# Splitting an expert's second weights: five blocks on ScalarE and VectorE, three on GpSimd

### What is the reference?

```python
def _moe2_ref(x, w_gate, w_output_gate, w1, w2) -> np.ndarray:
    ...
    for e in range(E):                       # E = 8, x: 1792 x 768
        mask = e_idx == e
        ...
        h = np.maximum(x[mask] @ w1[e], 0.0)     # w1[e]: 768 x 1024
        ye = h @ w2[e]                           # w2[e]: 1024 x 768
        out[mask] = gate_w[mask, None] * eom[mask, e, None] * ye
    return out.astype(np.float32)
```

### Which lines change?

VectorE's copies of w2 are gone: ScalarE makes the high parts of blocks 0 to 4 and VectorE their low parts. GpSimd waits until the low parts of blocks 0 to 4 are there, then makes both parts of blocks 5 to 7, three copies first, then three subtractions. ScalarE scales both halves of y, and does so after the relu of the first half of h. TensorE takes three of the six blocks of up half B ahead of the turning of h, where it took two, and runs 96 transposes of the identity into an unused bank before it turns the first rows of the routed part. The low parts of w2 lie at other places in memory.

```diff
+        HEAD = 5
+        TAIL = C2 - HEAD
...
-                for c in range(C2):
-                    sp.wait_ge(w2_low, C2 * e + c + 1)
-                    load_w2(e + 1, c)
+                for c in range(HEAD):
+                    sp.wait_ge(w2_low_head, HEAD * e + c + 1)
+                    load_w2(e + 1, c)
+                for c in range(HEAD, C2):
+                    sp.wait_ge(w2_low_tail, TAIL * e + c - HEAD + 1)
                     load_w2(e + 1, c)
...
             with pool.Fori(0, E) as e:
                 first, end = tiles_of(pool, e)
+
+                pool.wait_ge(w2_low_head, HEAD * e + HEAD)
                 pool.wait_ge(tile_done, first + 1)
-                for c in range(C2):
-                    if c < HALF_C:
-                        pool.wait_ge(w2_high_act, HALF_C * e + c + 1)
-                    else:
-                        pool.wait_ge(w2_high_dve, HALF_C * e + c - HALF_C + 1)
-                    pool.tensor_tensor(w2_lo[c][:], w2_raw[c][:], w2_hi[c][:].bitcast(F32), ALU.subtract).then_inc(w2_low, 1)
+                for c in range(HEAD, C2):
+                    pool.wait_ge(w2_loaded[c], 16 * e + 16)
+                pool.wait_ge(tail_free, e + 1)
+                pool.tensor_tensor(gate[:], gate[:], gate[:], ALU.mult).then_inc(tail_free, 1)
+                for c in range(HEAD, C2):
+                    pool.tensor_copy(w2_hi[c][:], w2_raw[c][:]).then_inc(w2_high_tail, 1)
+                for c in range(HEAD, C2):
+                    pool.wait_ge(w2_high_tail, TAIL * e + c - HEAD + 1)
+                    pool.tensor_tensor(w2_lo[c][:], w2_raw[c][:], w2_hi[c][:].bitcast(F32), ALU.subtract).then_inc(w2_low_tail, 1)
...
-            def scale_half(n):
+            def scale_sums(n):
                 act.wait_ge(tile_done, n + 1)
                 act.wait_ge(y_stored, 16 * n + 16)
-                act.activation(y[:, 0:HALF], banks[:, SUM, 0:HALF], ACT.Copy, scale=scales[:, ds(n, 1)]).then_inc(y_set_act, 1)
+                for j in range(2):
+                    act.activation(y[:, j * HALF:(j + 1) * HALF], banks[:, SUM + j, 0:HALF], ACT.Copy,
+                                   scale=scales[:, ds(n, 1)]).then_inc(y_set, 1)
...
+            def tile(n):
+                act.wait_ge(up_a_done, n + 2)
+                act.activation(h[:, 0:HALF_F], banks[:, UP_A, 0:HALF_F], ACT.Relu).then_inc(h_a_set, 1)
+                scale_sums(n)
+                act.wait_ge(h_a_turned, n + 1)
...
-                for c in range(HALF_C):
-                    act.wait_ge(w2_loaded[c], 16 * e + 16)
-                    act.copy(w2_hi[c][:], w2_raw[c][:]).then_inc(w2_high_act, 1)
+                for c in range(HEAD):
+                    high_w2(e, c)
...
-                dve.wait_ge(tile_done, first + 1)
-                for c in range(HALF_C, C2):
-                    dve.wait_ge(w2_loaded[c], 16 * e + 16)
-                    dve.tensor_copy(w2_hi[c][:], w2_raw[c][:]).then_inc(w2_high_dve, 1)
+                for c in range(HEAD):
+                    low_w2(e, c)
...
+            with pe.Fori(0, 12) as _:
+                for _ in range(8):
+                    pe.transpose(banks[:, 7, 0:P], ident[:], ident[:])
             turn_rows(0)
...
+                for k in range(KD // 2):
+                    up_block(e, k, 1)
+                pe.wait_ge(h_a_set, n + 1)
+                turn_hidden(H_A, 0).then_inc(h_a_turned, 1)
+                for k in range(KD // 2, KD):
+                    mm = up_block(e, k, 1)
```

More of the change, by code:

```diff
@@ L139, in attention_moe_kernel @@
         w1_low = sem("w1_low")
-        w2_high_act = sem("w2_high_act")
-        w2_high_dve = sem("w2_high_dve")
-        w2_low = sem("w2_low")
+        w2_high_head = sem("w2_high_head")
+        w2_high_tail = sem("w2_high_tail")
+        w2_low_head = sem("w2_low_head")
+        w2_low_tail = sem("w2_low_tail")
         row_loaded = sem("row_loaded")
@@ L155, in attention_moe_kernel @@
         tile_done = sem("tile_done")
-        y_set_act = sem("y_set_act")
-        y_set_dve = sem("y_set_dve")
+        y_set = sem("y_set")
+        y_numbers_set = sem("y_numbers_set")
         y_stored = sem("y_stored")
@@ L160, in attention_moe_kernel @@
         passed = sem("passed")
+        tail_free = sem("tail_free")
         xt_turned = sem("xt_turned")
@@ L254, in attention_moe_kernel @@
         turnstile = lsb("turnstile", [QP, 1])
+        gate = lsb("gate", [QP, 1])
         row_table = lsb("row_table", [QP, TABLE], I32)
@@ L291, in attention_moe_kernel @@
         at[0] = x_tail
-        w2_lo = [lsb(f"w2_lo{c}", [P, DM], F32R) for c in range(6)]
+        w2_lo = {c: lsb(f"w2_lo{c}", [P, DM], F32R) for c in (0, 1, 4, 5, 6, 7)}
         assert at[0] <= layer_base - PAIRS * S * 4
         at[0] = xlo_tail
-        w2_lo += [lsb(f"w2_lo{c}", [P, DM], F32R) for c in range(6, C2)]
+        for c in (2, 3):
+            w2_lo[c] = lsb(f"w2_lo{c}", [P, DM], F32R)
+        assert at[0] <= layer_base - PAIRS * S * 4 + (B - 1) * KD * S * 4
         h = lsb("h", [P, F2])
@@ L314, in attention_moe_kernel @@
         RANK_BANK = 6
+        W1_PIECES = [(half, k) for half in range(2) for k in range(KD)]
+        HEAD = 5
+        TAIL = C2 - HEAD
         LOGITS_AT, PIECES_AT, RANKS_AT, STORE_AT = 0, 2, 2 + 2 * TB, 4 + 2 * TB
@@ L569, in _ @@
             pool.memset(turnstile[:], 0.0).then_inc(passed, 1)
+            pool.memset(gate[:], 0.0).then_inc(tail_free, 1)
             pool.iota(int_io[:], pattern=[[1, TABLE]], base=0, channel_multiplier=0).then_inc(io_set, 1)
@@ L601, in store_tile @@
             def store_tile(n):
-                pool.wait_ge(y_set_act, n + 1)
-                pool.wait_ge(y_set_dve, n + 1)
+                pool.wait_ge(y_set, 2 * n + 2)
+                pool.wait_ge(y_numbers_set, n + 1)
                 pool.wait_ge(passed, n + 1)
@@ L815, in load_rows, with high_w1, high_w2 @@
                 act.dma_start(xrow[:], sorted_rows[ds(row, BT)]).then_inc(row_loaded, 16)
-            def scale_half(n):
+            def scale_sums(n):
                 act.wait_ge(tile_done, n + 1)
                 act.wait_ge(y_stored, 16 * n + 16)
-                act.activation(y[:, 0:HALF], banks[:, SUM, 0:HALF], ACT.Copy, scale=scales[:, ds(n, 1)]).then_inc(y_set_act, 1)
+                for j in range(2):
+                    act.activation(y[:, j * HALF:(j + 1) * HALF], banks[:, SUM + j, 0:HALF], ACT.Copy,
+                                   scale=scales[:, ds(n, 1)]).then_inc(y_set, 1)
+            def high_w1(e, half, k):
+                cols = slice(half * HALF_F, half * HALF_F + HALF_F)
+                act.wait_ge(w1_loaded[k], 16 * e + 16)
+                act.copy(w1_hi[k][:, cols], w1_raw[k][:, cols]).then_inc(w1_high, 1)
+            def high_w2(e, c):
+                act.wait_ge(w2_loaded[c], 16 * e + 16)
+                act.copy(w2_hi[c][:], w2_raw[c][:]).then_inc(w2_high_head if c < HEAD else w2_high_tail, 1)
             act.wait_ge(table_set, 4)
@@ L824, in _ @@
             load_rows(1)
+            def tile(n):
[3 more added lines that the diff above has]
+                act.wait_ge(h_a_turned, n + 1)
+                act.copy(h_hi[:, 0:HALF_C].rearrange("p c n -> p (c n)"), banks[:, H_A, 0:HALF_F]).then_inc(h_a_high, 1)
+                act.wait_ge(up_b_done, n + 2)
+                act.activation(h[:, HALF_F:F2], banks[:, UP_B, 0:HALF_F], ACT.Relu).then_inc(h_b_set, 1)
+                read_turned_rows(n + 1)
+                load_rows(n + 2)
+                act.wait_ge(h_b_turned, n + 1)
+                act.copy(h_hi[:, HALF_C:C2].rearrange("p c n -> p (c n)"), banks[:, H_B, 0:HALF_F]).then_inc(h_b_high, 1)
@@ L825, in _ @@
             with act.Fori(0, E) as e:
                 first, end = tiles_of(act, e)
[L827 to L831, removed]
+                act.wait_ge(up_a_done, first + 1)
+                for k in range(KD):
+                    high_w1(e, 0, k)
@@ L832, in _ @@
+                act.wait_ge(up_b_done, first + 1)
+                for k in range(KD):
+                    high_w1(e, 1, k)
                 act.wait_ge(tile_done, first + 1)
-                for c in range(HALF_C):
-                    act.wait_ge(w2_loaded[c], 16 * e + 16)
-                    act.copy(w2_hi[c][:], w2_raw[c][:]).then_inc(w2_high_act, 1)
+                for c in range(HEAD):
+                    high_w2(e, c)
                 with act.Fori(first, end) as n:
[L837 to L848, removed]
@@ L849, in _ @@
-            scale_half(all_tiles(act))
+                    tile(n)
+            scale_sums(all_tiles(act))
         @block.vector
@@ L1122, in keep_meta, with set_numbers_of @@
                 dve.tensor_copy(numbers[:, ds(n + 1, 1)], xrow[:, DM + 1:DM + 2].bitcast(I32)).then_inc(meta_set, 1)
-            def scale_half(n):
-                dve.wait_ge(tile_done, n + 1)
+            def set_numbers_of(n):
                 dve.wait_ge(y_stored, 16 * n + 16)
                 dve.wait_ge(meta_set, 2 * n + 2)
```

(67 more changed lines are left out.)

### What did one profiled run look like?

One profiled execution on the slowest core, in us unless ns is written; L12 is line 12 of the kernel. 1 busy time (PEld: TensorE's weight loads), 2 busy tenths in 40 slices (PEclk: granted clock), 3 DMA queues, 4 the chain that ended last, 5 costly groups with the idle time before them and its releaser, 6 DMA issues.

```text
span 1192.8 us, 17668 instructions
## 1 busy us (share of the span) xinstructions
PE 1122.8 (94%) x5480; PEld 940.1 (79%) x5481; DVE 646.7 (54%) x1025; ACT 607.4 (51%) x991; POOL 511.1 (43%) x374
## 2 busy tenths in 40 slices
PE   4999999999999999999999999993999969999997
PEld 3666666666799999999999999993788857988786
DVE  6888888888355546454645542324441584242441
ACT  5888888887444435544444424322451534242451
POOL 6444555453445324453444422231642476014642
PEclk9999999999999999999999999997899989999999
DMA  2243222223233323325233434512653577125611
GB/s 71 62 125 85 57 58 58 58 58 106 91 107 122 112 80 107 106 82 177 79 106 106 152 133 171 189 56 74 225 188 115 186 275 248 52 92 199 237 40 53
DMA packets 118695, 140.14 MB, mean 117 GB/s; under 512 B 30739, under 2 KB 90643, under 8 KB 118656
## 3 DMA queue, kind: packets, MB, share of 16 engines
q1 hardware_dynamic: 113264, 120.81, 31.3%
q0 software_dynamic: 2800, 11.71, 2.6%
q10 hardware_dynamic: 2592, 7.12, 1.8%
HBM read 124.74 MB, written 16.17 MB: 118 GB/s over the span
## 4 chain that ended last, share of the span: by engine, by line
PE 78%; POOL 8%; DVE 5%; issue 3%; ACT 2%; ACTq 1%; DMA 1%; SPq 0%; POOLq 0%; DVEq 0%
PE banks L1217 12%; POOL w_lo L619 7%; PE banks L1313 7%; PE banks L1320 7%; PE banks L1317 7%; PE banks L1254 7%; PE banks L1256 7%; PE banks L1255 7%; PE banks L1378 5%; PE banks L1179 3%; PE banks L1202 3%; PE banks L1203 3%; ACT w_hi L831 2%; PE banks L1365 2%; PE banks L1367 2%
## 5 line engine op out<-in xcount | busy, mean ns | idle before, releaser
L551 POOL TENSOR_TENSOR wout_lo<-w_raw,wout_hi 128x768 fp32r<-128x768 f32 x64 | 119.2, 1863 | 269.1 <-ACT wout_hi L722 262.9
L619 POOL TENSOR_TENSOR w_lo<-w_raw,w_hi 128x768 fp32r<-128x768 f32 x64 | 135.8, 2155 | 118.0 <-ACT w_hi L835 115.7
L1217 PE MATMUL banks<-prob,v_ones 112*128 112x448 f32 x384 | 167.9, 541 | 0.7 <-ACT even_raw L669 0.7
L938 DVE TENSOR_TENSOR g_raw<-g_raw 128x448 f32<-128x448 f32 x64 | 53.7, 839 | 167.9 <-ACT g_raw L732 167.9
L1313 PE MATMUL banks<-g_hi,wout_lo 128*128 128x448 f32 x384 | 144.0, 375 | 0.0
L1254 PE MATMUL banks<-xhi,win_lo 128*128 128x448 f32 (+1 forms) x384 | 141.0, 367 | 1.1 <-DVE logits L981 1.1
L1317 PE MATMUL banks<-g_lo,wout_hi 128*128 128x448 f32 x384 | 141.9, 369 | 0.0
L1320 PE MATMUL banks<-g_hi,wout_hi 128*128 128x448 f32 x384 | 141.8, 369 | 0.0
L1255 PE MATMUL banks<-xlo,win_hi 128*128 128x448 f32 (+1 forms) x384 | 140.4, 366 | 0.0
L1256 PE MATMUL banks<-xhi,win_hi 128*128 128x448 f32 (+1 forms) x384 | 140.3, 365 | 0.0
L510 POOL TENSOR_TENSOR rrms<-msq,neg_half 112x8 f32<-112x8 f32 x48 | 78.6, 1638 | 127.4 <-DVE msq L872 127.2
(11 more groups left out here) (169 smaller groups left out, 2312.7 us busy)
## 6 DMA issues: line engine op xcount, KB each, us to landing
w_raw<-in_moe_w_in_dram SPq DMA_DIRECT2D x64, 384.0 KB, 4.0
w_raw<-in_moe_w_out_dram SPq DMA_DIRECT2D x64, 384.0 KB, 4.5
w_raw<-in_moe_w_dram SPq DMA_DIRECT2D x48, 512.0 KB, 5.9
w_raw<-in_moe_w_dram SPq DMA_DIRECT2D x64, 384.0 KB, 4.5
xrow<-sorted_rows ACTq DMA_DIRECT2D x18, 386.0 KB, 3.1
qk_raw<-in_q_dram SPq DMA_DIRECT2D x48, 112.0 KB, 2.3
qk_raw<-in_k_dram SPq DMA_DIRECT2D x48, 112.0 KB, 2.2
v_ones<-in_v_dram SPq DMA_DIRECT2D x48, 112.0 KB, 2.5
```

Source lines behind the costliest of these rows:

```text
L551: pool.tensor_tensor(wout_lo[c % 2][:], w_raw[c % RAW][:, 1], wout_hi[c % 2][:].bitcast(F32), ALU.subtract).then_inc(w_out_low, 1)
L619: pool.tensor_tensor(w2_lo[c][:], w2_raw[c][:], w2_hi[c][:].bitcast(F32), ALU.subtract).then_inc(w2_low, 1)
L1217: mm = pe.matmul(weigh, v_ones[r][:, t], prob[m % 3][:, t], start=(t == 0), stop=(t == TB - 1))
```

### How long did it take before?

| | |
|---|---|
| time, median of 3 (lowest to highest) | 1196.82 us (1196.52 to 1197.4) |
| time of the profiled execution | 1194.48 us |
| its span | 1192.8 us |
| TensorE matmul busy | 1122.8 us, 94% |
| VectorE busy | 646.7 us, 54% |
| ScalarE busy | 607.4 us, 51% |
| GpSimd busy | 511.1 us, 43% |
| routed part, from the first turned rows to the end | 829.6 to 1192.8 us |

### Faster or slower?

Run time went down by 2.9%.

The changed kernel takes 1162.4 us (median of 4, 1160.85 to 1162.59); the kernel before, on the same chip, 1196.67 us (median of 4). The ratio is 0.9712, 95% interval 0.9695 to 0.9729: faster by 34.3 us. The profiled execution took 1160.85 us, its span is 1158.8 us, 34.0 less than before.

The account below looks back on a forecast made before the run. TensorE was taken to set the end, held at every expert's first tile. 19 us over eight experts and about 8 us at one single-tile expert, with 0.5 us added at the end, made 27 us less: 1170 us, range 1163 to 1181.

Parts of the forecast that it names:

- GpSimd's lateness: At an expert's first tile, GpSimd's eight w2 subtractions end at 1085.8; three blocks come late, costing TensorE 2.4 us.
- 2.4 us per expert: Net gain at each expert's first tile: 2.4 plus 0.5 less 0.5 us, 19 us over eight experts.
- forecast wait of 0.5 us at the last block: After the change, GpSimd's last subtraction ends near 1083.7, so TensorE misses that w2 block by some 0.5 us.
- the way to the other side: GpSimd's copies take some 3 us each beside VectorE, last blocks about 3 us later, end near 1212 us; slower: 0.04.
- about 1.0 us of the 1.49 stays: TensorE's 1.49 us wait for h: one more ScalarE copy, h ahead of y, one more TensorE block leave about 1.0.
- the 8 of the prediction: At the one single-tile expert, most of VectorE's slowing by GpSimd (17.16 instead of 7.31 us) goes, about 8 us.
- GpSimd held back: At the single-tile expert, GpSimd starting behind VectorE, with shorter work, removes most of their overlap, about 8 us.
- Scaling y on ScalarE alone: At the kernel's end, scaling y on ScalarE alone adds 0.5 us.
- gain nothing: The transposes ahead of the routed part bring no gain, since ScalarE's splits set that stage.

### Why was the prediction right or wrong?

The forecast was 1170 us (1163 to 1181); the measured 1162.4 lies just below that range. The direction held, and so did the mechanism in the main; the gain, 34.3 us, was put at 27.

**Main cause.** Before, TensorE was held twice at the first tile of nearly every expert: about 1.5 us for h, the hidden rows behind the relu, which ScalarE makes late (six of eight experts), and about 2.3 us for GpSimd's last w2 blocks (seven of eight). The change removes both, and has to remove both to bring the whole: with only the new split of w2 in the kernel before it took 1182.76 us (13.7 less), with the old split put back into the changed kernel, so that the new order, y on ScalarE and the transposes stay, 1188.28 us (7.7 less than the 1195.97 beside it), and with all of it 34.3 less. Some 13 us appear only when the two stand together. Removing one wait lets the other grow: with the old split and the new order TensorE waited for GpSimd's blocks 29 times instead of 21; with the split alone the wait for h went from 1.49 to 2.24 us (16.9 us in all, 9.2 before), and in four experts the granted clock fell behind it, for about 6 us by estimate. These two, 16.9 and 6 us, come near the 20.6 us that the rest of the change brings on top of the split.

**GpSimd's lateness, judged right.** The prediction took 2.4 us per expert off; after the change no wait for GpSimd is left. Its copy was put at 1.1 us and measured 0.79; that is 0.9 us over three copies. The forecast wait of 0.5 us at the last block became 0.8 us to spare. Some 0.5 us of the difference was in the forecast's own sum: from 1074.4, when VectorE was to be done, three copies of 1.1 us and three subtractions of 1.84 end at 1083.2 and not at 1083.7. The starts of GpSimd and of TensorE's down blocks both came about 1 us earlier in the tile than forecast, which nearly cancels. The price of the way to the other side, GpSimd's work at some 3 us apiece beside VectorE, was not met either: before, four of its subtractions beside VectorE took 8.89 us, 2.2 each, and the copies ran behind VectorE's work on w2.

**The wait for h, mis-sized.** This is the step that failed: "about 1.0 us of the 1.49 stays". Nothing stayed, in any usual expert. The step counted the one more w2 copy, h ahead of y, and the third up block, and passed over an edit that the excerpt of the diff and the text on the change leave out too: ScalarE now issues the next rows' load ahead of its copy of the second half of h. The three terms that it counted do come to 1.0 us: 1.49, and 0.76 for the copy, less 0.57 for the half of y and some 0.7 for the up block. ScalarE idles 1.2 us before an expert's first weight copy with the load there, and 2.4 us with the load behind the copy, as before, and the 1.2 us are more than that 1.0. With that line alone put back, TensorE waits 1.1 us for h again (7.1 us in eight places), and the kernel takes 1166.57 us. That is nearly the 1.0 us that the prediction kept. The two mis-sized terms, 1.0 for h and 0.5 for GpSimd's last block, make 1.5 us per expert. Outside the first tile and the experts with one tile that is about 7 us over some five experts: the time from one tile's turned rows to the next's fell there by 19.4 us in sum, where 2.4 us per expert gives about 12. y's place was counted rightly: with y ahead of h again the kernel took 1166.26 us.

**The single-tile experts, right in sum, wrong in number.** There are two experts with one tile of 128 rows, not one. The three intervals around them, from one tile's turned rows to the next's, fell by 14.9 us (72.4 to 57.5); three times 2.4 us and the 8 of the prediction make 15.2. That the sum fits so well with the number of experts wrong is in part luck. Before, GpSimd went from eight subtractions of one expert nearly straight to those of the next, and VectorE's twelve w1 subtractions for the next expert took 17.16 us beside it, and 7.31 behind the second of the two, where GpSimd had ended; after, with three copies and three subtractions, 8.89 and 9.22. The Trainium skill says why such work gets in each other's way: by "SBUF — State Buffer", section "Who interferes with whom", a VectorE instruction with two inputs in SBUF contends with a GpSimd instruction that reads SBUF, the ports that the two share are an exclusive lock, and the order of issue decides which of them blocks. This case agrees in both directions: VectorE's 17.16 us instead of 7.31 and, with GpSimd's explicit wait taken out, a GpSimd instruction of 0.19 us that stood for 7.66 us. That wait was longer than any one instruction of VectorE (0.61 to 0.89 us): GpSimd did not get in between them.

**GpSimd's explicit wait, not the cause.** The prediction gave part of the gain to "GpSimd held back". Without GpSimd's wait for VectorE's five low parts the kernel took 1164.06 us, 1.7 us more, with overlapping intervals: VectorE, when it is subtracting already, holds GpSimd off by itself. What the wait does is settle the first expert, where GpSimd would go first and VectorE's pieces take 11.44 us. What remains as the source of the gain is how little GpSimd has to do.

**The ends.** Scaling y on ScalarE alone cost 0.3 us at the end (0.5 forecast). The 96 transposes were to "gain nothing", since ScalarE's splits set that stage. The first tile went from 18.0 to 16.9 us, and the granted clock in 829 to 841 us from 0.50 to 0.72. ScalarE's work there begins behind the turning of the first rows, which took 1.51 us before and in the kernel with only the new split, both without transposes, and 0.87 with them. That makes some 0.6 of the 1.1 us theirs by estimate; a kernel without the transposes alone was not run, so this is not shown.

### What carries over to other kernels?

When an engine waits twice in one stage, price each wait as it will be with the other gone, and expect that the gain of a pair of edits can exceed the sum of each alone (here 34.3 against 13.7 and 7.7 us). Follow the helper engine's whole queue back to its last free moment: a load issued one place earlier, with no arithmetic in it, moved ScalarE's next expert by 1.2 us and was worth 4 us. Read the whole diff for such lines. And give GpSimd few pieces beside a VectorE that subtracts in SBUF: count the two as one engine there.

### What did the hardware show that was not expected?

Without GpSimd's wait for VectorE, a GpSimd instruction on one column, 0.19 us by itself, stood for 7.66 us while VectorE's subtractions ran on one behind the other: the gaps between VectorE's instructions did not let it in. VectorE lost nothing (7.32 us for twelve pieces). With the order reversed, GpSimd first, they took 11.44 us.

TensorE's clock did not follow the length of a wait alone: in the kernel with only the new split it fell to the lower level behind waits of 2.23 to 2.25 us in four experts of one execution, and stayed at the full one behind waits of 2.25, 2.24 and 1.96 us in three; behind waits of 1.5 us in the kernel before, the intervals of the usual experts show no fall. Where it fell, the interval was 1.6 us longer (22.2 against 20.6).
